# Gate weights folded into the second weight matrix: logits as eight more columns of the second product

## The edit

At the start each of the 16 chunks (128 x 320) of `w_out` is transposed in three pieces and multiplied with `w_gate`; the 128 x 8 results are split into a high and a low part and put in front of the 320 columns of the chunk, so that the second product has 328 columns and its first 8 are the logits. The transposes of `x2` and the products with `w_gate` in the blocks are gone, and so are their copies. `x2` has one buffer in place of two, the three banks of a block are copied in two instructions in place of six, and the expert is chosen in step 4 of the next block, not in step 12. The pieces of the weights come in another order, nine of twelve are split in the first half in place of four, and the filler matmuls of `keep_busy` are left to the first tile alone. Apart from that, the attention's transposes of q and k and its state products go over 104 columns or rows (64 + 40) in place of 128.

```diff
+    PW = HP + D
+    DMX = DM + E
-    RANKS_AT, SCATTER_AT, STORED_AT, SPLIT_AT = 1, 4, 9, 5
+    CHOOSE_AT, RANKS_AT, SCATTER_AT, STORED_AT, SPLIT_AT = 4, 6, 9, 14, 5
...
-        ffn_order = [(0, (j, 0)) for j in range(3)] + [(1, 0), (1, 1)] + [(0, (j, 1)) for j in range(3)]
-        ffn_order += [(1, n) for n in range(2, len(cuts(NF)))]
+        ffn_order = [(1, n) for n in range(3)] + [(0, (j, 0)) for j in range(3)]
+        ffn_order += [(1, n) for n in range(3, len(cuts(NF)))] + [(0, (j, 1)) for j in range(3)]
-        FIRST_AT = (4, 6, 8, 9)
-        BLOCK0_AT = (0, 1, 3, 5, 6, 8, 10, 12)
+        FIRST_AT = (3, 3, 6, 6, 7, 8, 8, 9, 9)
+        BLOCK0_AT = (0, 2, 4)
+        FOLD_FIRST = {4: (0, 1, 2), 7: (3, 4, 5), 8: (6, 7, 8), 10: (9, 10, 11), 11: (12, 13)}
+        FOLD_BLOCK0 = {1: (14, 15)}
...
-                for j in range(TB):
-                    copy_rows(par, j)
+                act.copy(x2[:, :, DMX:E + GATE], banks_o[:, :, E + 2 * P:DMX])
+                act.copy(x2[:, :, 0:DMX], banks_o[:, :, 0:DMX]).then_inc(x2_copied, 1)
...
-                if static(b) and c < TB and d in (2, 3):
+                if static(n) and n == 0 and d in (2, 3):
                     keep_busy(bank_o[1], 5)
...
-                            ins = pe.transpose(dst[:, a * P:(a + 1) * P],
-                                               src[:, par, 2 * a:2 * a + 2, :].rearrange("p h e -> p (h e)"), ident[:, :])
+                            ins = pe.transpose(dst[0:PW, a * P:(a + 1) * P],
+                                               src[:, par, 2 * a:2 * a + 2, :].rearrange("p h e -> p (h e)")[:, 0:PW], ident[:, :])
...
-                        ins = pe.matmul(bank_a[:, a * 2 * DV:(a + 1) * 2 * DV],
-                                        kw[:, par, 2 * a:2 * a + 2, :].rearrange("p h e -> p (h e)"),
+                        ins = pe.matmul(bank_a[0:PW, a * 2 * DV:(a + 1) * 2 * DV],
+                                        kw[:, par, 2 * a:2 * a + 2, :].rearrange("p h e -> p (h e)")[:, 0:PW],
...
-                if not (static(m) and m in (0, BLOCKS - 1)) and TURN_AT <= f < CHOOSE_AT:
-                    ins = turn_x2(m, f, m_par)
...
+            def turn_wout(c):
+                n = ffn_order.index((1, c // CH))
+                slot = ffn_slot(n)
+                pe.wait_ge(raw_in[slot], 32 * (n // FFN_RING + 1))
+                need(pe, woutT_copied, c - 1)
+                for i, col in enumerate((0, P, DM - P)):
+                    ins = pe.transpose(bank_o[c % 2][:, i * P:(i + 1) * P], raw[:, slot, c % CH * DM + col:c % CH * DM + col + P], ident[:, :])
+                ins.then_inc(woutT_ready, 1)
+            def fold_gate(c):
+                pe.wait_ge(woutT_copied, c + 1)
+                for i in range(3):
+                    ins = pe.matmul(bank_o[c % 2][:, 3 * P + c // 2 * E:3 * P + (c // 2 + 1) * E], woutT[:, c % 2, i * P:(i + 1) * P], wg[:, i, :],
+                                    start=(i == 0), stop=(i == 2))
+                ins.then_inc(fold_ready, 1)
...
+                    if f == 0:
+                        pe.wait_ge(fold_split, 1)
-                        ins = pe.matmul(bank_o[j][:, 0:DM], part[:, r, t], w[:, f, :],
+                        ins = pe.matmul(bank_o[j][:, 0:DMX], part[:, r, t], w[:, f, :],
                                         start=(f == 0 and n == 0), stop=(f == NF - 1 and n == 2))
...
-            turn_block(2, last, 1, bank_o)
             ex_transpose_x(1, 1, 0)
             ex_transpose_h(0)
             ex_first(1, 0)
-            block_logits(2, bank_o[1])
+            block_ranks(last, bank_o[2])
```

More of the change, by code:

```diff
@@ L183, in build @@
         bank_h = [bank("bank_h0"), bank("bank_h1")]
-        bank_o = [bank(f"bank_o{j}") for j in range(TB)]
+        banks_o = ctx.enter_context(nc.psum_tensor("banks_o", [P, TB, 512], F32))
+        bank_o = [banks_o[:, j, :] for j in range(TB)]
         bank_a, bank_b, bank_c = bank("bank_a"), bank("bank_b"), bank("bank_c")
@@ L211, in build @@
         ffn_acc, x2_copied, x2_stored = sem("ffn_acc"), sem("x2_copied"), sem("x2_stored")
[L212 to L215, removed]
+        choice_steps, shift_ready, exp_ready, hot_ready = (
+            sem(n) for n in ("choice_steps", "shift_ready", "exp_ready", "hot_ready"))
+        last_acc = sem("last_acc")
+        woutT_ready, woutT_copied, fold_ready, fold_hi, fold_split = (
+            sem(n) for n in ("woutT_ready", "woutT_copied", "fold_ready", "fold_hi", "fold_split"))
         ranks_ready, ranks_copied, dest_steps, dest_ready, rows_free = (
@@ L301, in ffn_pieces_at @@
             if m is None and step in FIRST_AT:
-                return [FIRST_AT.index(step)]
+                return [n for n, at_step in enumerate(FIRST_AT) if at_step == step]
             if static(m) and m == 0 and step in BLOCK0_AT:
@@ L327, in ffn_slot, with raw_piece @@
             return RING_AT + n % FFN_RING
+        def raw_piece(slot, hi, cols):
+            flat = raw[:, slot, 0:cols]
+            return flat if len(hi.shape) == 2 else flat.rearrange("p (c n) -> p c n", n=DM)
         def raw_count(e, n):
@@ L400, in load_ffn @@
                 need(sp, lo_split, n + 1 - FFN_RING)
+                was_out, before = ffn_order[n - FFN_RING] if n >= FFN_RING else (0, 0)
+                if was_out:
+                    sp.wait_ge(woutT_ready, cuts(NF)[before][1])
                 is_out, of = ffn_order[n]
@@ L541, in split_lo @@
                 pool.wait_ge(hi_split, number)
-                pool.tensor_tensor(lo, raw[0:rows, slot, 0:cols], hi[0:rows].bitcast(F32), ALU.subtract).then_inc(lo_split, 1)
+                pool.tensor_tensor(lo, raw_piece(slot, hi, cols), hi.bitcast(F32), ALU.subtract).then_inc(lo_split, 1)
             def half(tiles, m):
@@ L576, in half @@
                         if step == SCATTER_AT and later:
-                            scatter(1 - block_par(tiles))
+                            scatter()
                         if step == STORED_AT and later:
                             pool.sem_inc(rows_free, 1)
-                        if tiles is None and step == 10:
-                            pool.wait_ge(dest_ready, BLOCKS)
-                            scatter(0)
                     for n in ffn_pieces_at(m, step):
@@ L642, in split_hi @@
                 act.wait_ge(raw_in[slot], count)
-                act.copy(hi, raw[:, slot, 0:cols]).then_inc(hi_split, 1)
+                act.copy(hi, raw_piece(slot, hi, cols)).then_inc(hi_split, 1)
             act.wait_ge(gate_dve, 3)
@@ L654, in start_tile @@
                 act.wait_ge(qT_ready, n + 1)
-                act.copy(qT[:, par, :, :].rearrange("p a t -> p (a t)"), bank_q[:, :]).then_inc(qT_copied, 1)
+                act.copy(qT[0:PW, par, :, :].rearrange("p a t -> p (a t)"), bank_q[0:PW, :]).then_inc(qT_copied, 1)
                 act.wait_ge(kT_ready, n + 1)
-                act.copy(kT[:, par, :, :].rearrange("p a t -> p (a t)"), bank_k[:, :]).then_inc(kT_copied, 1)
+                act.copy(kT[0:PW, par, :, :].rearrange("p a t -> p (a t)"), bank_k[0:PW, :]).then_inc(kT_copied, 1)
             start_tile(0, 0)
@@ L672, in ghi, with copy_x2, copy_rows, copy_woutT @@
                 act.copy(g_hi[:, r, :], g[:, s, :]).then_inc(ghi_ready, 1)
-            def copy_x2(m, par):
+            def copy_x2(m):
                 act.wait_ge(ffn_acc, m * NF + NF)
                 act.wait_ge(rows_free, m + 1)
-                for j in range(TB):
-                    copy_rows(par, j)
-            def copy_rows(par, j):
-                act.copy(x2[:, par, j, DM:GATE], bank_o[j][:, 2 * P:DM])
-                act.copy(x2[:, par, j, 0:DM], bank_o[j][:, 0:DM]).then_inc(x2_copied, 1)
+                act.copy(x2[:, :, DMX:E + GATE], banks_o[:, :, E + 2 * P:DMX])
+                act.copy(x2[:, :, 0:DMX], banks_o[:, :, 0:DMX]).then_inc(x2_copied, 1)
+            def copy_rows(j):
+                act.copy(x2[:, j, DMX:E + GATE], bank_o[j][:, E + 2 * P:DMX])
+                act.copy(x2[:, j, 0:DMX], bank_o[j][:, 0:DMX]).then_inc(x2_copied, 1)
+            def copy_woutT(c):
+                act.wait_ge(woutT_ready, c + 1)
+                need(act, fold_ready, c - 1)
+                act.copy(woutT[:, c % 2, :], bank_o[c % 2][:, 0:3 * P]).then_inc(woutT_copied, 1)
+            def split_fold_hi():
+                act.wait_ge(fold_ready, NF)
+                act.copy(by_bank(wout_hi), folded()).then_inc(fold_hi, 1)
             def take_ranks(m):
@@ L738, in half @@
                         split_hi(n, *expert_piece(0, n), raw_count(0, n))
+                    if m is None and step <= 10:
+                        for c in fold_at(m, step):
+                            copy_woutT(c)
                     for j, d in chunk_tile(step, m) if tiles else ():
@@ L749, in half @@
                             act.activation(osig[:, :, :], o_in[:, par, :, :], ACT.Exp, scale=-1.0).then_inc(oexp_ready, 1)
```

(75 more changed lines are left out.)

142 lines of the change are left out of this document (58 added, 84 removed).

## The program it belongs to

```python
h = x @ w_in                      # 3072 x 320 by 320 x 2048
r = np.maximum(h, 0.0)
g = r * r
x2 = g @ w_out                    # 2048 x 320
...
logits = x2 @ w_gate              # 320 x 8
expert_idx = np.argmax(logits, axis=1)
probs = softmax(logits); gate_w = probs[n, expert_idx]
out[mask] = gate_w * (np.maximum(x2[mask] @ w1[e], 0.0) @ w2[e])
```

## Where the time went without the edit

| | |
|---|---|
| time, median of 3 runs | 826.23 us (825.38 to 827.09) |
| the profiled execution, its span | 829.43 us, 827.5 us |
| PE busy | 788.0 us, 95% |
| PEld busy | 750.2 us, 91% |
| DVE, ACT, POOL busy | 585.9, 243.2, 360.6 us |
| chain that ended last | PE 63%, issue 18%, POOL 6%, DVE 6% |
| matmuls of the second product (L1409) | 3 x 384, 368.7 us busy |
| first and last start of L1409 | 65.2 and 568.6 us |

### Its profile

How to read it: one execution, slowest core, us unless ns; L and a number is a source line. 1 busy time by engine, 2 the same in 40 slices (tenths; PEclk the granted TensorE clock), 3 DMA queues, 4 the chain that set the end, 5 groups by cost and what they waited for, 6 DMA issues and landing times.

```text
span 827.5 us, 17406 instructions
## 1 busy us (share of the span) xinstructions
PE 788.0 (95%) x5334; PEld 750.2 (91%) x5335; DVE 585.9 (71%) x1124; ACT 243.2 (29%) x578; POOL 360.6 (44%) x330
## 2 busy tenths in 40 slices
PE   7869899999999999999999999998989999999994
PEld 7869899999999999999999999998979899998983
DVE  5967886667667766765867666676876777777772
ACT  3134234334333334332433333445000112021330
POOL 4326754533433533532533443245410364338792
PEclk9779899999999999999999999999999999999998
DMA  9776843333330441333423300435421061616640
GB/s 175 163 165 129 197 80 59 58 58 59 71 71 18 95 67 37 80 59 58 87 58 59 80 8 1 170 106 152 127 64 29 19 215 25 187 24 190 190 148 24
DMA packets 154390, 75.76 MB, mean 92 GB/s; under 512 B 108015, under 2 KB 148463, under 8 KB 154320
## 3 DMA queue, kind: packets, MB, share of 16 engines
q1 hardware_dynamic: 142128, 48.86, 28.8%
q10 hardware_dynamic: 9120, 17.30, 6.9%
q0 software_dynamic: 3072, 8.68, 2.8%
HBM read 62.89 MB, written 13.18 MB: 92 GB/s over the span
## 4 chain that ended last, share of the span: by engine, by line
PE 63%; issue 18%; POOL 6%; DVE 6%; POOLq 2%; ACT 2%; DMA 2%; SPq 0%; ACTq 0%; DVEq 0%
PE bank_h L1242 21%; PE bank_o L1409 19%; PE bank_b L1304 5%; POOL expert_w L542 5%; PE bank_c L1296 2%; PE bank_c L1309 2%; PE bank_a L1315 2%; PE bank_o L1489 2%; PE bank_h L1388 1%; PE bank_a L1284 1%; PE bank_h L1464 1%; PE bank_b L1284 1%; PE bank_c L1323 1%; DVE decay L970 1%; PE bank_o L1248 1%
## 5 line engine op out<-in xcount | busy, mean ns | idle before, releaser
L595 POOL TENSOR_TENSOR g_lo<-g,g_hi 128x384 fp32r<-128x384 f32 x111 | 120.6, 1086 | 228.8 <-ACT g_hi L672 228.2
L542 POOL TENSOR_TENSOR expert_w<-raw,expert_w 128x1024 fp32r<-128x1024 f32 (+2 forms) x48 | 105.1, 2217 | 110.9 <-ACT expert_w L643 110.6
L672 ACT CAST g_hi<-g 128x384 fp32r<-128x384 f32 x128 | 66.0, 516 | 267.5 <-DVE g L835 259.4
L1409 PE MATMUL bank_o<-wout_hi,g_hi 128*128 128x320 f32 x384 | 129.5, 337 | 3.6 <-POOL g_lo L595 2.5
L1409 PE MATMUL bank_o<-wout_hi,g_lo 128*128 128x320 f32 x384 | 119.7, 312 | 0.0
L1409 PE MATMUL bank_o<-wout_lo,g_hi 128*128 128x320 f32 x384 | 119.5, 311 | 0.0
L1489 PE MATMUL bank_o<-expert_w,hT_hi 128*128 (+1 forms) x448 | 101.4, 314 | 4.7 <-DVE hT_lo L1174 2.9
L643 ACT CAST expert_w<-raw 128x1024 fp32r<-128x1024 f32 (+2 forms) x48 | 44.0, 980 | 187.1 <-PE bank_h L1468 127.1
L835 DVE TENSOR_TENSOR g<-relu 128x384 f32<-128x384 f32 x128 | 75.6, 590 | 19.0 <-ACT relu L732 12.2
L1409 PEld LDWEIGHTS bank_o<-wout_hi,g_hi 128*128 128x128 f32 x384 | 73.2, 191 | 8.1 <-POOL g_lo L595 3.3
L1489 PEld LDWEIGHTS bank_o<-expert_w,hT_hi 128*128 128x128 f32 x448 | 74.0, 188 | 5.7 <-issue 5.7
(11 more groups left out here) (268 smaller groups left out, 1653.1 us busy)
## 6 DMA issues: line engine op xcount, KB each, us to landing
forget_bc<-forget_rows SPq DMA_DIRECT2D x48, 256.0 KB, 4.4
raw<-in_moe_w_dram ACTq DMA_DIRECT2D x12, 512.0 KB, 4.1
raw<-in_moe_w_dram ACTq DMA_DIRECT2D x12, 480.0 KB, 6.3
ex_x<-regions SPq DMA_DIRECT2D x28, 192.0 KB, 2.3
q_in<-in_q_dram SPq DMA_DIRECT2D x24, 160.0 KB, 3.3
k_in<-in_k_dram SPq DMA_DIRECT2D x24, 160.0 KB, 4.0
v_in<-in_v_dram SPq DMA_DIRECT2D x24, 160.0 KB, 4.3
o_in<-in_o_gate_dram SPq DMA_DIRECT2D x24, 160.0 KB, 4.2
```

The lines of the kernel that those rows point to most:

```text
L542: pool.tensor_tensor(lo, raw[0:rows, slot, 0:cols], hi[0:rows].bitcast(F32), ALU.subtract).then_inc(lo_split, 1)
L595: pool.tensor_tensor(g_lo[:, r, :], g[:, s, :], g_hi[:, r, :].bitcast(F32), ALU.subtract).then_inc(glo_ready, 1)
L672: act.copy(g_hi[:, r, :], g[:, s, :]).then_inc(ghi_ready, 1)
L1409: ins = pe.matmul(bank_o[j][:, 0:DM], part[:, r, t], w[:, f, :], start=(f == 0 and n == 0), stop=(f == NF - 1 and n == 2))
```

## Expected

The prediction took TensorE to bound the blocks, so work leaving a block shortens it one for one. Its terms summed as 826 - 24 + 4 - 4 + 7 - 1 = 808 us, between 798 and 818.

## Measured

Run time stayed within half a per cent, up by 0.31%.

| | before | after |
|---|---|---|
| time, median of 20 runs | 827.35 us (825.2 to 829.16) | 830.93 us (825.28 to 835.12) |
| ratio to before, 95% interval | | 1.0031 (1.0018 to 1.0045) |
| profiled execution, span | 827.5 us | 829.1 us |
| mean granted clock | 0.975 | 0.957 |
| PE busy | 788.0 us | 788.1 us |

The change makes the kernel 0.3% slower, where 808 us was forecast. The runs of after also differ among themselves, and the long ones have the lower granted clock: 835.12 us at 0.949, 825.28 us at 0.965.

The account below looks back on a forecast made before the run.

Parts of the forecast that it names:

- 15.8 were forecast: Start: the fold adds 144 records, 15.8 us, all before the first second product.
- 4 less were forecast: Stretch to the end: 4 us less, from the last 27 records and 1 us of waits.
- Removed records are worth 0.11 us each, one for one, as TensorE bounds the blocks: Blocks and around the last block: 216 transposes and logit records removed at 0.11 us each save 23.8 us.
- 11.6 were forecast: Four blocks, from block 1's q transposes to block 5's: 11.6 us less, 2.9 us for each block.
- Eight more columns cost 0.004 us a matmul: Second product: 8 columns added to 1152 matmuls cost about 0.004 us each, 4 us together.
- The 104 columns shorten 352 loads if a load goes by its columns: Attention: 352 weight loads shorten by 7 us if a load goes by its columns, otherwise nothing; 4 us taken.
- The start grows by 7 us, as TensorE has gaps and loses 4 us of fillers: Start: fold adds 15.8 us, 40 removed filler records save about 4, TensorE has gaps; 7 us longer.
- Weight pieces wanted earlier would hold the start up as well: Start: DMA engines at 0.99, five more weight pieces wanted; a fold waiting for its piece holds the attention up.
- The choice comes sooner at the last block, worth 1 or 2 us: Last block: the earlier choice saves 1 or 2 us of waits before the first expert slots; 1 taken.
- The strongest way to the other side: Start: fold's waits for weight pieces and copies cost some 25 us, low clock behind; 104 columns give nothing; 830 us.

## Afterwards

### Why the prediction was wrong

The kernel after takes 830.93 us against 827.35, ratio 1.0031 (1.0018 to 1.0045); 808 us was forecast. **The main cause is the price of the fold (the transposes of `w_out` and its products with `w_gate`) at the start: it took 30.6 us of TensorE's time there, mostly at a low clock, where 15.8 were forecast, and the start grew by 12.5 us, nearly all of the 13.7 us that the blocks gave back.** With the fold left out of an otherwise equal kernel (its logits are then copies of other columns of `w_out`) the loop over the blocks was reached at 127.33 us in place of 140.65 (before: 127.16), 13.3 us sooner. Two things more were against the change. The place of the loop's head (its first instruction, to which TensorE goes back twice) in TensorE's instruction stream was an unlucky one: with nothing changed but the number of instructions ahead of the loop, four blocks took 249.0 us in place of 256.5, though those instructions lengthened the start by 8.0 us and the whole took 831.86 us. And the first expert slots took 2.8 us longer, where 4 less were forecast. With the filler matmuls put back ahead of the loop, which moves its head at a price of 1.0 us, the kernel after took 823.64 us, ratio 0.9943 (0.9921 to 0.9966), and was faster than before.

Point by point:

- **Removed records are worth 0.11 us each, one for one, as TensorE bounds the blocks: right in the sum.** With the loop's head well placed, four blocks took 248.9 us where before took 261.8, 12.9 us less; 11.6 were forecast. No run takes these records out by themselves.
- **Eight more columns cost 0.004 us a matmul: right.** Eighteen in a row take 2.63 us in before (564.19 to 566.82 us) and 2.70 in after (562.91 to 565.61).
- **The 104 columns shorten 352 loads if a load goes by its columns: right for the state's products alone.** Eight of those records take 0.66 us to the next start (92.82 to 93.48 us) where they took 0.81 in before (74.96 to 75.77), about 104/128 of it; four transposes of q take 0.44 us in both. 160 records of 0.02 us are 3 us; 4 were taken. The Trainium skill, "TensorE: Matmul & The Clock Gate", section "LDWEIGHTS (loading the stationary operand)", has a load go by its columns and not by its rows. The state's products agree; the transposes, with 128 moving columns for 104 loaded ones, show no shortening of the distance here.
- **The start grows by 7 us, as TensorE has gaps and loses 4 us of fillers: the step that failed, by its price.** The forecast took its 15.8 us for the fold's 144 records from a row in a block, at full clock, and put no figure to waits. At the start the granted clock was 0.57, 0.60 and 0.54 in three stretches of 20 us, twelve of the records took 2.42 us, and the six places in TensorE's queue at which the fold stands took 30.6 us together, 3.0 of them waits for ScalarE's copies of the transposed chunks. The removed fillers had taken 7.3 us there. So the work added was 23.3 us and not 12, and the start grew by 12.5. The overlap was about right: a little over half of the added work stayed, as the forecast had it. Before's own row of the stretch (0.66 between 50 and 60 us) showed the low clock, and the prediction read only the busy time and the DMA share in it.
- **Weight pieces wanted earlier would hold the start up as well: wrong.** Without the fold, but with the same nine pieces in the new order, the first second product came later than in before (72.61 us in place of 65.22), but the loop was reached within 0.2 us of it.
- **Not in the sum at all: the loop's head.** After has stalls of 1.4 and 2.4 us at each of the two returns of the loop, then a low clock (0.79 over 8 us, 0.61 over 4 us); before had one stall of 0.9 and of 1.1 us there. Four kernels with other numbers of instructions ahead of the loop, which they reached between 127 and 148 us, took 248.8 to 249.5 us for the four blocks, and after 256.5, so that it is the place and not the moment. The Trainium skill, "Runtime: NRT & Kernel Launch", section "Instruction fetch mechanics", says that instructions come in blocks of 256 by an own DMA queue, read ahead in sequence, and that a taken branch out of the two blocks at hand waits for a fetch. The trace agrees in this much: the instruction queue's packets are of 16 KB (41 for 0.67 MB in before), the second stall stands three matmuls behind the head, and 80 instructions more remove it. By that rule the head may have lain just ahead of a block's end, so that two blocks had to be fetched one after the other; no run here shows that fetch itself.
- **The choice comes sooner at the last block, worth 1 or 2 us: wrong in sign.** It came sooner and so met GpSimd's splits of expert weights, subtractions of 128 x 1024 elements; two VectorE instructions of 0.17 us took 2.38 and 2.05 us. TensorE waited 5.4 us for the second expert slot in place of 1.65, and behind the wait the clock was low (0.72 between 572 and 584 us, 1.00 in before), so that the next product took 5.8 us and not 3.8. These 5.8 us more ate the 2.9 us of the 27 records gone there, the transposes and logits of the last block. Put back at its old place, the choice left waits of 0.64 and 1.73 us, but no gain of the whole was shown.
- **The strongest way to the other side was named**, the fold's waits and a low clock at the start, for 25 us, with 830 us at its end. The mechanism was there, but the start grew by 12.5 us; that the time came out near 830 us is luck, as the loop's head and the first expert slots, which that way did not have, made up the rest.

### What to carry to other kernels

Work moved from a full loop into a start "with gaps" is priced at the clock that the start has, not at the loop's, and its place in an in-order queue decides how much of a gap it can use: sum its timeline there before counting the gain. When a kernel with a hardware loop changes in any way ahead of it, compare the passes of the loop at fixed marks and look for stalls marked "issue" behind the return: 80 instructions moved 7.5 us there, and cost 8.0 us where they stood. A small instruction moved earlier on VectorE isn't free when GpSimd works through large tiles at that time, and TensorE pays for a long wait twice where its clock is low behind it.

### What the runs showed of the hardware

- The place of a loop's head in TensorE's instructions: stalls of 1.36 and 2.44 us at a return in after, one of 0.89 us with 80 instructions more ahead of it (1.15 us at the other return).
- VectorE beside GpSimd: in all three orders of the choice, the slow instructions (2.38 and 2.05 us; 2.22, 2.24 and 1.46; 2.08 and 1.57) are `TENSOR_TENSOR` with SBUF inputs, of 24 elements; `TENSOR_REDUCE` between them stays at 0.17 us. In after one `COPY` of 3 elements in SBUF was slow as well, 1.39 us, so it is not two-input instructions alone. The Trainium skill, "GPSIMD Engine Reference", section "1. Specifications", has GpSimd share its SBUF interfaces with VectorE, in contention with VectorE's instructions of two SBUF inputs. The trace agrees for those: they last up to as long as one whole split of GpSimd, of which five take 10.54 us.
- Semaphore instructions in TensorE's queue aren't free: 80 lengthened a wait from 4.54 to 10.3 us and, in the kernel without the fold, 112 to 15.2 us; by the difference of the two, an estimate, some 0.15 us each.
- Fillers raised the granted clock of the start (0.60 to 0.83 and 0.54 to 0.66) and gained nothing there: they took 7.0 us themselves, and the loop was reached 1.0 us later.
